# Three chunks' attention regrouped inside five units, the last unit's x transposed by DMA, on one Trainium2 core

### What does this kernel compute?

```python
def _attn_ref(q, k, v, alpha):                      # all (4, 8, 768, 48)
    state = np.zeros((B, H, D, D), dtype=np.float32)
    for t in range(S):
        state = alpha[:, :, t, :, None] * state + np.einsum('bhd,bhe->bhde', k[:, :, t], v[:, :, t])
        y[:, :, t] = np.einsum('bhd,bhde->bhe', q[:, :, t], state)
    return y

def _moe_ref(x, g_ln, w_ch1, w_ch2):                # d_model 384, hidden 1536
    mu, var = mean and variance of x over the last axis
    xn = (x - mu) / np.sqrt(var + 1e-06) * g_ln
    return x + np.maximum(xn @ w_ch1, 0.0) @ w_ch2

def _moe2_ref(x, w_ch1, w_ch2):
    u = x + np.real(np.fft.fft(np.fft.fft(x, axis=1), axis=2))
    un = normalised u
    return u + np.maximum(un @ w_ch1, 0.0) @ w_ch2
```

### What does the change do?

In units ONE[4] to ONE[8], now named REGULAR, the third chunk's scores, increments and outputs move from slots 6, 7, 8 to 5, 6, 7. In slot 5 the second chunk's carried outputs (its products with the state) are issued between the up and the down product, and the third chunk's scores after the down product. ScalarE and VectorE get a function of their own for these units with new orders: the range check of alpha a slot up, the split and joins of x a slot earlier in part, the split of the next unit's first k from slot 10 to the end of slot 11. The last unit's x is transposed by DMA as in the others. On SyncE, the turned copy of rows (2, 0) with its wait on a store goes from ahead of the table loads to behind the last unit's second k transpose, and (2, 2) behind the transpose of x.

```diff
@@ -53,9 +53,8 @@
         self.scores, self.increments, self.outputs = (0, 3, 6), (1, 4, 7), (2, 5, 8)
-        self.q_slots, self.k_slots, self.split_slots = {3: 2}, {1: 1, 4: 2}, {2: 1, 5: 2}
+        self.q_slots, self.k_slots = {3: 2}, {1: 1, 4: 2}
         self.next_slot, self.next_k_slot, self.next_q_slot = 6, 8, 10
-        self.next_split_slot = 10
         self.rows_slot, self.range_slot = 9, 3
@@ -93,15 +92,13 @@
 ONE += [Unit(2 * b + half + 1, b, UT * half, UT, half) for b in range(1, B) for half in range(2)]
-ONE[4].q_slots = {0: 1, 3: 2}
 ONE[3].next_k_slot, ONE[3].next_q_slot, ONE[3].rows_slot = 10, None, 8
-ONE[3].next_split_slot = JH - 1
-for u in ONE[4:]:
-    u.k_turned = True
-for u in ONE[4:-1]:
-    u.x_turned, u.x_before, u.units_before = True, ONE[4].base, ONE[4].n
-ONE[-1].nth_transpose = 4
-FIRST_TURNED = ONE[4].base
+REGULAR = ONE[4:]
+for u in REGULAR:
+    u.k_turned = u.x_turned = True
+    u.x_before, u.units_before = REGULAR[0].base, REGULAR[0].n
+    u.scores, u.increments, u.outputs = (0, 3, 5), (1, 4, 6), (2, 5, 7)
+FIRST_TURNED = REGULAR[0].base
 N1 = len(ONE)
@@ -110,9 +107,9 @@
         if isinstance(b, int) and b == half == 0:
-            self.nth_transpose = 5
+            self.nth_transpose = 4
         else:
-            self.x_turned, self.x_before, self.units_before = True, ONE[4].base + 2 * UT, ONE[4].n + 2
+            self.x_turned, self.x_before, self.units_before = True, REGULAR[0].base + UT, REGULAR[0].n + 1
@@ -626,7 +623,7 @@
             AFTER_K = {5: (0, 0), 6: (0, 2), 7: (1, 1)}
-            AFTER_STORE = {5: (0, 1), 6: (1, 0), 7: (1, 2), 8: (2, 0)}
+            AFTER_STORE = {5: (0, 1), 6: (1, 0), 7: (1, 2)}
             for u in ONE[3:]:
@@ -646,14 +643,17 @@
             turn_k(ONE[-1], 1)
+            x1_stored(3)
+            turn_rows(2, 0)
             turn_k(ONE[-1], 2)
             turn_rows(2, 1)
-            turn_rows(2, 2)
             sp.wait_ge(s_ready, ONE_CHUNKS)
...
             load_rows(0)
+            turn_x(ONE[-1])
+            turn_rows(2, 2)
             split.dma(sp, TABLES[PIECES:])
@@ -926,24 +926,44 @@
                         copy_y(u, c)
-                if slot in u.split_slots and u.k_turned:
-                    split_k(u, u.split_slots[slot])
                 if slot == u.range_slot:
...
                     check_below(u)
-                if u.x_turned and slot == 9:
+                for k in TRANSPOSES_ONE.get(slot, ()):
+                    high_xT(u, k, g_col[:, k:k + 1])
+                if slot == JH - 1 and following.k_turned:
+                    split_k(following, 0)
+
+            def side_regular(u, following, slot):
+                if slot == 0:
+                    copy_kT(u, 0)
+                if slot == 2:
+                    split_k(u, 1)
+                    check_above(u)
+                    copy_y(u, 0)
+                if slot == 3:
+                    copy_kT(u, 1)
+                    check_below(u)
+                if slot == 4:
+                    split_k(u, 2)
+                if slot == 5:
+                    copy_y(u, 1)
+                if slot == 6:
+                    copy_kT(u, 2)
+                if slot == 7:
+                    copy_y(u, 2)
+                if slot == 8:
                     for c in range(UT):
                         split_x(u, c, xn_one)
-                if slot == 10 == u.next_split_slot and following and following.k_turned:
-                    split_k(following, 0)
-                if u.x_turned and slot in JOINS:
-                    for c in JOINS[slot]:
+                if slot == 10:
+                    for c in range(UT):
                         join_x(u, c)
-                for k in TRANSPOSES_ONE.get(slot, ()):
-                    high_xT(u, k, g_col[:, k:k + 1])
-                if slot == JH - 1 == u.next_split_slot and following.k_turned:
-                    split_k(following, 0)
+                if slot == 11:
+                    for k in range(KD):
+                        high_xT(u, k, g_col[:, k:k + 1])
+                    if following:
+                        split_k(following, 0)
@@ -1009,13 +1029,15 @@
             unit_one(ONE[0], side_zero)
-            for u in range(1, N1 - 2):
+            for u in (1, 2):
                 unit_one(ONE[u], lambda j: side_one(ONE[u + 1], ONE[u + 2], j))
+            for u in range(3, N1 - 2):
+                unit_one(ONE[u], lambda j: side_regular(ONE[u + 1], ONE[u + 2], j))
...
                 m.act_relu(act, ONE[-2], j)
-                side_one(ONE[-1], None, j)
+                side_regular(ONE[-1], None, j)
                 if j == 5:
@@ -1262,24 +1284,18 @@
                     next_state(u, u.increments.index(slot))
-                if u.x_turned and slot == 8:
-                    prepare_k(following, 0)
                 if slot in u.outputs:
                     add_odd(u, u.outputs.index(slot))
-                if u.x_turned and slot == 8:
-                    final_statistics(u)
-                if u.x_turned and slot == 9:
-                    normalise(u, x_rows(u), xn_one)
                 if slot != 3 or u.n == 2:
...
                     prepare_q(following, 0)
-                if slot == u.next_k_slot and slot < JH - 1 and following and not u.x_turned:
+                if slot == u.next_k_slot and slot < JH - 1 and following:
                     prepare_k(following, 0)
-                if slot == u.rows_slot and not u.x_turned:
+                if slot == u.rows_slot:
                     final_statistics(u)
-                if slot == u.rows_slot + 1 and not u.x_turned:
+                if slot == u.rows_slot + 1:
                     normalise(u, x_rows(u), xn_one)
@@ -1287,6 +1303,45 @@
                     prepare_k(following, 0)
+
+
+            def side_regular(u, following, slot):
+                if slot == 0:
+                    mask(u, 0)
+                    if u is REGULAR[0]:
+                        prepare_q(u, 1)
+                if slot == 1:
+                    prepare_k(u, 1)
+                    next_state(u, 0)
+                if slot == 2:
+                    prepare_q(u, 2)
+                    add_odd(u, 0)
+                if slot == 3:
+                    prepare_k(u, 2)
+                    mask(u, 1)
+                if slot == 4:
+                    next_state(u, 1)
+                if slot == 5:
+                    add_odd(u, 1)
+                    mask(u, 2)
+                if slot == 6:
+                    if following:
+                        bound_alpha(following)
+                    next_state(u, 2)
+                    if following:
+                        prepare_q(following, 0)
+                if slot == 7:
+                    add_odd(u, 2)
+                    final_statistics(u)
+                if slot == 8:
+                    normalise(u, x_rows(u), xn_one)
+                    if following:
+                        prepare_k(following, 0)
+                if slot == 10 and following:
+                    prepare_q(following, 1)
+                if slot == 11:
+                    for k in range(KD):
+                        low_xT(u, k, g_col[:, k:k + 1])
@@ -1454,7 +1509,8 @@
             def side_of(u):
-                return lambda j: side_one(ONE[u + 1], ONE[u + 2] if u + 2 < N1 else None, j)
+                side = side_regular if ONE[u + 1] in REGULAR else side_one
+                return lambda j: side(ONE[u + 1], ONE[u + 2] if u + 2 < N1 else None, j)
@@ -1663,6 +1719,11 @@
+            def ahead_of_down(u, slot):
+
+                if slot in u.outputs and slot in u.scores:
+                    outputs_carried(u, u.outputs.index(slot))
+
             def side_one(u, slot):
@@ -1672,7 +1733,7 @@
                         outputs_within(u, c)
-                    if slot == u.outputs[c]:
+                    if slot == u.outputs[c] and slot not in u.scores:
                         outputs_carried(u, c)
@@ -1764,12 +1825,14 @@
-            def unit(u, side, up_ready=None, down_ready=None, last=False):
+            def unit(u, side, up_ready=None, down_ready=None, last=False, attending=None):
...
                     m.pe_up(pe, u, j)
+                    if attending:
+                        ahead_of_down(attending, j)
                     if j >= LAG:
@@ -1786,10 +1849,11 @@
             for u in range(1, N1 - 1):
-                unit(ONE[u], lambda j: side_one(ONE[u + 1], j))
+                unit(ONE[u], lambda j: side_one(ONE[u + 1], j), attending=ONE[u + 1])
...
                 if j == 1:
+                    attention_done(ONE[-1])
                     pe.wait_ge(split.low_done, TABLES.start + FT)
```

### Where does the old version spend its time?

The page is one execution under the profiler, slowest core; times in us unless marked ns, Lnnn a source line. Parts: engine busy times, 40 slices in busy tenths (PEclk is TensorE's granted clock), DMA queues, the critical chain, the costliest instruction groups (busy, mean ns, idle before and its releaser), DMA issues.

```text
span 767.0 us, 16935 instructions
## 1 busy us (share of the span) xinstructions
PE 748.0 (98%) x6907; PEld 721.7 (94%) x6907; DVE 456.1 (59%) x1056; ACT 296.1 (39%) x511; POOL 59.6 (8%) x124
## 2 busy tenths in 40 slices
PE   8999999999999899998999999999999999999998
PEld 8889899998988889987999999999999999999998
DVE  7888777767566576664595774337444573343322
ACT  3443233425443454354243335142431535141511
POOL 1100000000000000000003200210012000300000
PEclk9999999999999999998999999999999999999999
DMA  9362223263543533433523512040103202010100
GB/s 245 115 168 75 68 82 91 59 172 87 116 103 72 134 86 96 109 90 75 174 83 113 196 52 32 32 135 32 32 32 103 62 0 62 0 31 32 32 32 32
DMA packets 75409, 64.05 MB, mean 84 GB/s; under 512 B 42388, under 2 KB 70280, under 8 KB 75336
## 3 DMA queue, kind: packets, MB, share of 16 engines
q1 hardware_dynamic: 75336, 63.03, 30.9%
HBM read 43.65 MB, written 13.37 MB: 74 GB/s over the span
## 4 chain that ended last, share of the span: by engine, by line
PE 80%; DVE 7%; DMA 5%; ACT 4%; issue 2%; SPq 1%; POOL 0%; DVEq 0%; ACTq 0%; POOLq 0%
PE h L128 12%; PE h L130 11%; PE h L129 11%; PE acc L128 10%; PE acc L130 10%; PE acc L129 10%; DMA kT_planes<-k_planes 3%; PE side_bank L1635 3%; PE side_bank L129 2%; DMA xT_planes<-x_planes 2%; PE side_bank L130 2%; PE side_bank L128 2%; PE h L1746 2%; PE side_bank L1578 2%; DVE F_inv L1124 1%
## 5 line engine op out<-in xcount | busy, mean ns | idle before, releaser
L202 DVE SCALAR_TENSOR_TENSOR hT_low<-h,hT_high 128x384 fp32r<-128x384 f32 (+1 forms) x204 | 108.3, 531 | 193.5 <-ACT hT_high L197 192.8
L128 PE MATMUL h<-xnT_high,w_high 128*128 128x384 f32 (+1 forms) x612 | 208.5, 341 | 2.1 <-DVE xnT_low L1229 1.2
L197 ACT ACTIVATE hT_high<-h 128x384 fp32r<-128x384 f32 (+1 forms) x204 | 95.9, 470 | 291.9 <-PE h L130 291.6
L130 PE MATMUL h<-xnT_high,w_low 128*128 128x384 f32 (+1 forms) x612 | 199.9, 327 | 0.0
L129 PE MATMUL h<-xnT_low,w_high 128*128 128x384 f32 (+1 forms) x612 | 199.8, 326 | 0.0
L128 PE MATMUL acc<-w_high,hT_high 128*128 128x384 f32 x576 | 193.9, 337 | 4.6 <-DVE hT_low L202 4.6
L130 PE MATMUL acc<-w_high,hT_low 128*128 128x384 f32 x576 | 193.1, 335 | 0.0
L129 PE MATMUL acc<-w_low,hT_high 128*128 128x384 f32 x576 | 192.7, 335 | 0.0
L128 PEld LDWEIGHTS h<-xnT_high,w_high 128*128 128x128 f32 x612 | 115.4, 189 | 7.4 <-issue 2.3
L129 PEld LDWEIGHTS h<-xnT_low,w_high 128*128 128x128 f32 x612 | 115.8, 189 | 0.0
L130 PEld LDWEIGHTS h<-xnT_high,w_low 128*128 128x128 f32 x612 | 115.5, 189 | 0.0
(11 more groups left out here) (152 smaller groups left out, 816.7 us busy)
## 6 DMA issues: line engine op xcount, KB each, us to landing
stage<-w_dram SPq DMA_DIRECT2D x24, 384.0 KB, 3.8
x_scratch<-x_unit SPq DMA_DIRECT2D x8, 576.0 KB, 3.1
a_in<-alpha_dram SPq DMA_DIRECT2D x6, 672.0 KB, 5.1
q_in<-q_dram SPq DMA_DIRECT2D x6, 672.0 KB, 7.0
k_in<-k_dram SPq DMA_DIRECT2D x6, 672.0 KB, 5.6
v_in<-v_dram SPq DMA_DIRECT2D x6, 576.0 KB, 3.9
xb<-x_scratch SPq DMA_DIRECT2D x4, 576.0 KB, 4.5
xb<-x_turned SPq DMA_DIRECT2D x4, 576.0 KB, 7.6
```

What stands on the lines that cost most here:

```text
L128: pe.matmul(out, wh, xh, start=start, stop=False)
L130: return pe.matmul(out, wl, xh, start=False, stop=stop)
L197: act.activation(self.hT[0][:, j % H_SLOTS, 0:u.cols], self.hps[j % H_BANKS][:, 0:u.cols], ACT.Relu).then_inc(self.h_high, 1)
L202: dve.scalar_tensor_tensor(out=self.hT[1][:, j % H_SLOTS, 0:u.cols], in0=self.hps[j % H_BANKS][:, 0:u.cols], scalar=0.0, in1=self.hT[0][:, ...
```

### What were the times without the change?

| | before |
|---|---|
| median of 3 | 766.77 us (764.79 to 768.56) |
| profiled execution | 768.51 us, span 767.0 us |
| TensorE (PE) busy | 748.0 us, 98% |
| TensorE weight loads (PEld) | 721.7 us, 94% |
| VectorE (DVE) | 456.1 us, 59% |
| ScalarE (ACT) | 296.1 us, 39% |
| mean granted clock of TensorE | 0.996 |
| chain that ended last, by engine | PE 80%, DVE 7%, DMA 5%, ACT 4%, issue 2% |

### Did it help?

The edit saved 1.7% of the run time.

The changed kernel takes 753.69 us (median; 753.24 to 754.89) beside 766.49 us for the kernel before in the same comparison: ratio 0.9834, 95% interval 0.9807 to 0.9861, so 12.8 us faster, 10.7 to 14.8 by the interval.

The account below looks back on a forecast made before the run. The prediction took TensorE to bound the kernel, busy 748.0 of 767.0 us. Its terms, 6.4 + 1.0 + 4.0 - 2.0 = 9.4 us of gain, led to 757.5 us, range 752 to 766.

Parts of the forecast that it names:

- That TensorE alone counts: Whole kernel: TensorE, busy 748.0 of 767.0 us, bounds it; ScalarE, VectorE and DMAs matter only where they make it wait.
- The late k transpose of the last attending unit: Last attending unit, second k transpose: 3.0 us of wait and 3.4 us of clock, 6.4 us back.
- The clock term: Right behind the last attending unit's 3.0 us wait: granted clock 0.75 then 0.56 in two 5 us windows, costing 3.4 us.
- The forecast that the transpose would be issued some 3 us earlier: SyncE, last attending unit: without the turned copy and its wait ahead, tables and second k transpose go out some 3 us earlier.
- Unit ends: Ends of units: of 4.1 us waiting for the hidden tile's low part and 1.2 for x's, 4.0 us should go.
- The other waits for k: TensorE's waits for joined k besides the 3.0 us one: 2.4 us, expected to stay.
- The 2 us charged for new waits: TensorE: 2 us of new waits from the later first split and the third chunk's scores following the second's outputs.
- The two reasons for the charge: First split now behind the high parts of x; third chunk's scores within one slot of second's outputs: 2 us together.
- Transposes of the last x by DMA: Last unit: nine transposes of x leave TensorE, saving 1.0 us.

### Why was the prediction right, and where its terms were off?

**The main cause, and what it gave.** The change made the kernel 12.8 us faster because TensorE, which bounds it, lost nearly all of its waits in the attention part: 10.7 us before, 1.0 us after. With 1.0 us of transposes of x that left TensorE, and 1.7 us for a clock that no longer falls (what removing the idle time by filler work brought), that is 9.7 + 1.0 + 1.7 = 12.4 us of the 12.8 (waits from one profile, the rest of the sum at the median). The larger part comes from the third chunk's attention a slot earlier with the orders that follow from it: with only that part the kernel took 758.3 us, 8.7 us less than before. Putting back the turned copy alone cost 2.7 us and TensorE's transposes of the last x alone 1.3 us, so the three parts give 12.7 us.

**That TensorE alone counts: right.** VectorE and ScalarE were busier after (457.1 and 300.3 us, before 456.1 and 296.1), and the time fell.

**The late k transpose of the last attending unit, put at 3.0 us of wait and 3.4 us of clock: right cause, too large.** Moving only the turned copy away from ahead of the tables gave 4.6 us in the kernel before, which is the 3.0 us of wait and 1.7 us of clock, and putting it back cost 2.7 us in the changed one, where the wait was 2.0 us. The wait did go in full. The clock term was read from one profiled execution, one of the slowest; with filler work in place of the wait the clock stayed at full speed and the kernel gained only 1.7 us, and the executions of the kernel before at full clock are 1.9 us below its median. The forecast that the transpose would be issued some 3 us earlier failed: its input was ready only 1.5 us before it had been issued. The other 1.6 us came from a landing of 4.4 us where it had been 6.0, with the table loads issued long before: without the turned copies ahead of them they went out 3.4 us earlier, and the issue of the first two took 1.5 us where it had taken 5.25.

**Unit ends, put at 4.0 of 5.3 us: right mechanism, undersized.** All 5.3 us went. With the third chunk put back a slot, under the new orders, waits of 6.9 us at unit ends returned when the joins of x stood as before (770.6 us, with 7.2 us of waits for k beside them), and 13.7 us when they all stood in slot 10 (772.7 us): ScalarE then waits for x with the last hidden tile of the unit behind it. In the profiles the clock fell behind such waits too, for 3.4 and 6.8 us. So the new orders alone do not remove these waits and cost time without the slot; the slot under the old orders was not run.

**The other waits for k, expected to stay at 2.4 us: wrong.** 0.7 us was left. They went with the attention a slot up and the new orders; which of the two did it was not separated.

**The 2 us charged for new waits: wrong, the largest step that failed.** There were none worth it. TensorE had one new wait, of 0.3 us. The two reasons for the charge were each real, but covered. The first split of k behind the high parts of x: moving it back gave 753.4 us, no difference, because x arrives a slot earlier and the split is still in time; without that slot 7.2 us of waits for k stood behind it in the trace, though no run moved the split there. The third chunk's scores in the slot of the second's outputs: with those outputs issued behind the down product, TensorE waited five times 1.1 us and the kernel took 757.6 us; issued between up and down, the down product covers ScalarE's copy and VectorE's addition. The prediction should have set that 1.1 us against a down product of nine matmuls at 0.17 us each in the chain, 1.5 us, and charged nothing.

**Transposes of the last x by DMA, put at 1.0 us: right, but only in company.** Undone in the changed kernel it cost 1.3 us. Alone in the kernel before it made that 1.2 us slower: gaps of 1.03 and 0.64 us opened at the unit's end, and eleven of twelve executions had a mean clock below 1.00; the part of the clock is not settled.

The sum was then 9.4 us of gain for a measured 12.8: 2.0 us charged for nothing, 1.7 us of k waits and 1.3 us of unit ends not counted on, and 1.7 us of clock counted too high.

### What carries over to other kernels?

Where an engine that is not the bottleneck runs a fixed order, ask of every step that waits for a DMA what stands behind it: a join that waited for transposed data cost the bottleneck here because the next tile's work was queued after it, and moving the join mattered little (2.1 us) beside starting the data one slot earlier (19 us with the orders that rely on it). A dependent pair of small products on the busy engine can be put around a large independent one; set the round trip of the other engines (here 1.1 us) against its length before charging a wait. A part that pays in the whole may cost when done alone, as the DMA transpose did, so test parts in both directions. And before a low clock is priced from one profile, look at how often it comes: the times and clocks of all executions, or a run with filler work, give its cost at the median.

### What was not expected of the hardware?

A wait of TensorE of 2 to 3 us could be followed by a granted clock of 0.50 to 0.92 in windows of 5 us, but not always: the profile of the kernel with x by DMA alone had a wait of 2.3 us at the same place, and a clock of 1.00 there. In the kernel before, matmuls of the slow stretch follow each other by 0.32 us, and by 0.17 us once it ends. The clock of one profile is thus not its typical cost, 1.7 us here where the profile showed 3.4. The Trainium skill (TensorE: Matmul & The Clock Gate, Part 1) says that the number of matmuls at the slow clock at the start of one kernel differs from run to run. For a slow stretch in the middle the runs here show the like: the mean granted clock of 57 executions of the kernel before lies between 0.993 and 1.000.

A DMA transpose of k landed after 2.9 us at the least, 6.0 us behind table loads, and up to 8.1 us in the changed kernel; there one issued at 248.09 us behind the loads of alpha and q landed after 6.8 us. Two table loads took 1.5 us to issue right behind a store, and 5.25 us behind turned copies. The 28 filler matmuls of 128x128 in f32 are recorded as 56 in 6.25 us, 0.22 us for each of the 28, twice the 0.11 us of a transpose of the same size and type (nine, recorded as nine, in 0.98 us).
